# Softmax of the experts: adding EPS on GpSimd, and inverting the row sums of two steps with one VectorE instruction

## What was changed

Each row sum now gets its EPS in place from a GpSimd instruction, one for each step. VectorE no longer adds EPS; in every second step it inverts the sums of two steps (two neighbouring columns of all 128 partitions) with one reciprocal. GpSimd then scales two tiles one behind the other. As the reciprocal reads all 128 partitions of columns of which a 64-row tile fills half, GpSimd first sets all of `row_sum` to 1, and ScalarE's first exponent waits for that. After the last step GpSimd adds EPS once more and scales tiles 78 and 79.

```diff
+        sums_set = sem("b_sums_set")
...
             def scale(n):
...
-                pool.wait_ge(inverted, n + 1)
+                pool.wait_ge(inverted, n // 2 + 1)
...
-            def scale_last(b, e, i):
+            def add_eps(n):
+                total = row_sum[0:tile_rows[n % QT], n % STEPS // QT, n % QT:n % QT + 1]
+                pool.wait_ge(exp_done, n + 1)
+                nc.gpsimd.tensor_scalar(total, total, EPS, None, ALU.add).then_inc(eps_added, 1)
+                pool.wait_ge(eps_added, n + 1)
+
+            def scale_pair(b, e, i):
+
                 n = step_no(b, e, i)
                 if n > 0:
+                    add_eps(n - 1)
+                if n > 0 and n % 2 == 0:
+                    scale(n - 2)
                     scale(n - 1)
...
                 elif use == END[0] and b == batches - 1:
+                    add_eps(batches * STEPS - 1)
+                    scale(batches * STEPS - 2)
                     scale(batches * STEPS - 1)
...
-            over_segments(scale_last, k_hi_again)
+            nc.gpsimd.memset(row_sum[:, :, :], 1.0).then_inc(sums_set, 1)
+            pool.wait_ge(sums_set, 1)
+            over_segments(scale_pair, k_hi_again)
...
             def exponent(b, e, i):
                 n, rows = step_no(b, e, i), tile_rows[i]
+                if n == 0:
+                    act.wait_ge(sums_set, 1)
...
             def invert(n):
-                e, i = n % STEPS // QT, n % QT
-                rows = tile_rows[i]
-                inv = sum_inv[0:rows, e, i:i + 1]
-                dve.wait_ge(exp_done, n + 1)
-                nc.vector.tensor_scalar(inv, row_sum[0:rows, e, i:i + 1], EPS, None, ALU.add
-                                        ).then_inc(eps_added, 1)
+
+                m = n % STEPS
+                pair = slice(m - 1, m + 1)
                 dve.wait_ge(eps_added, n + 1)
-                nc.vector.reciprocal(inv, inv).then_inc(inverted, 1)
+                nc.vector.reciprocal(sum_inv[:, :, :].rearrange("p e i -> p (e i)")[:, pair],
+                                     row_sum[:, :, :].rearrange("p e i -> p (e i)")[:, pair]
+                                     ).then_inc(inverted, 1)
...
             def maximum(b, e, i):
...
-                if n > 0:
+                if n > 0 and n % 2 == 0:
                     invert(n - 1)
```

## The computation

```python
def _moe_ref(x, w_gate, wq, wk, wv, wo):      # x: 4 x 576 x 512, E = 4, Hd = 64
    ...                                        # w: softmax over the top 2 of 4 gates
    for e in range(E):
        q = x @ wq[e]
        k = x @ wk[e]
        v = x @ wv[e]
        scores = scale * (q @ k.transpose(0, 2, 1))
        causal = np.triu(np.ones((S, S), dtype=bool), 1)
        scores = np.where(causal, -1000000000.0, scores)
        scores = scores - scores.max(-1, keepdims=True)
        a = np.exp(scores)
        a /= a.sum(-1, keepdims=True) + 1e-09
        ye = a @ v @ wo[e]
        ...                                    # out += gate * ye
```

## The kernel as it stood

| | |
|---|---|
| median of 3 runs | 1203.11 us (1203.09 to 1205.3) |
| profiled execution, its own time | 1204.78 us |
| span of the profiled execution | 1203.0 us, mean granted TensorE clock 0.988 |
| busy over the span | TensorE 95%, weight loads 79%, VectorE 55%, ScalarE 45%, GpSimd 42% |
| busy from 650 to 700 us | TensorE 45.77, VectorE 34.25, ScalarE 29.56, GpSimd 13.90 us |
| busy from 700 to 750 us | TensorE 46.39, VectorE 30.29, ScalarE 28.50, GpSimd 13.59 us |

### One profiled run, no edit

The page is one execution under the profiler, slowest core; times in us unless marked ns, Lnnn a source line. Parts: engine busy times, 40 slices in busy tenths (PEclk is TensorE's granted clock), DMA queues, the critical chain, the costliest instruction groups (busy, mean ns, idle before and its releaser), DMA issues. The chain is left out here.

```text
span 1203.0 us, 19532 instructions
## 1 busy us (share of the span) xinstructions
PE 1142.0 (95%) x7232; PEld 955.8 (79%) x7232; DVE 664.0 (55%) x1500; ACT 543.8 (45%) x1131; POOL 503.9 (42%) x479
## 2 busy tenths in 40 slices
PE   6999999989999999998899989889999999999998
PEld 4777777767777877777778777579898989899896
DVE  4788877867888888867556666654121212122120
ACT  4666666555666666546564656633020201111010
POOL 5888899997888888733222222210000000000000
PEclk9999999999999999999999999989999999999999
DMA  8111111221121221003001010133100101010000
GB/s 202 60 57 54 53 54 54 60 60 33 58 60 60 60 60 41 21 4 137 1 1 41 1 41 27 41 111 95 53 1 4 50 1 52 0 52 0 27 1 27
DMA packets 47559, 54.56 MB, mean 45 GB/s; under 512 B 10992, under 2 KB 29424, under 8 KB 46960
## 3 DMA queue, kind: packets, MB, share of 16 engines
q1 hardware_dynamic: 47472, 53.42, 14.5%
HBM read 43.97 MB, written 9.44 MB: 44 GB/s over the span
## 5 line engine op out<-in xcount | busy, mean ns | idle before, releaser
L600 DVE TENSOR_REDUCE part_max<-psA 128x1 f32<-128x384 f32 x480 | 258.2, 556 | 66.6 <-PE psA L339 45.4
L529 ACT ACTIVATE pT<-psA 128x576 f32<-128x576 f32 x288 | 187.8, 653 | 166.0 <-PE psA L358 157.0
L251 POOL TENSOR_TENSOR pT<-pT 128x576 f32<-128x576 f32 x157 | 225.4, 1435 | 26.6 <-ACT pT L529 4.8
L339 PE MATMUL psA<-kT,qT 128*128 128x384 f32 x480 | 174.2, 387 | 12.9 <-DVE part_max L600 12.5
L372 PE MATMUL psA<-pT,v_raw 128*64 128x288 f32 x1152 | 153.8, 412 | 0.0
L1690 ACT ACTIVATE hid_hi<-psC 128x384 fp32r<-128x384 f32 x96 | 47.2, 492 | 197.7 <-PE psC L1615 197.7
L349 PE MATMUL psA<-qT,kT 128*128 128x288 f32 x576 | 132.7, 312 | 0.0
L1709 DVE SCALAR_TENSOR_TENSOR hid_lo<-psC,hid_hi 128x384 fp32r<-128x384 f32 x96 | 53.5, 557 | 137.5 <-ACT hid_hi L1690 137.5
L358 PE MATMUL psA<-qTm,kT 128*128 128x288 f32 x576 | 123.4, 296 | 0.2 <-ACT qTm L515 0.2
L339 PEld LDWEIGHTS psA<-kT,qT 128*128 128x128 f32 x480 | 88.0, 192 | 41.4 <-DVE part_max L600 22.8
L372 PEld LDWEIGHTS psA<-pT,v_raw 128*64 128x64 f32 x1152 | 76.9, 136 | 53.2 <-issue 6.4
(11 more groups left out here) (161 smaller groups left out, 1933.2 us busy)
## 6 DMA issues: line engine op xcount, KB each, us to landing
k_raw<-in_k SPq DMA_DIRECT2D x32, 288.0 KB, 2.9
v_raw<-in_v SPq DMA_DIRECT2D x32, 288.0 KB, 2.8
q_raw<-in_q SPq DMA_DIRECT2D x32, 256.0 KB, 3.3
w_raw<-in_moe_w_ch SPq DMA_DIRECT2D x1, 4096.0 KB, 13.9
u_rows<-x_all SPq DMA_DIRECT2D x16, 256.0 KB, 2.0
w_raw<-in_moe_w_ch SPq DMA_DIRECT2D x16, 256.0 KB, 2.7
u_first<-u_rows SPq DMA_DIRECT2D x3, 768.0 KB, 4.5
u_second<-u_rows SPq DMA_DIRECT2D x3, 768.0 KB, 4.7
```

What stands on the lines that cost most here:

```text
L251: nc.gpsimd.tensor_tensor(pT[:, KT, :], pT[:, KT, :], pT[:, j, :], ALU.add).then_inc(part_summed, 1)
L339: nc.tensor.matmul(maxes[n % 2][:, 0:PIECE], qT[h % 3][:, t * P:(t + 1) * P], kT[u][:, c * PIECE:(c + 1) * PIECE], start=True, stop=True). ...
L529: nc.scalar.activation(pT[:, j, :].rearrange("p (a c) -> p a c", a=2), scores[n % 2][:, :, 0:HALF], ACT.Exp, scale=0.5 * float(D) ** -0.5) ...
L600: nc.vector.tensor_reduce(part_max[u][:, t, c:c + 1], maxes[n % 2][:, 0:PIECE], AX.X, ALU.max).then_inc(max_freed[n % 2], 1)
```

## Timing with the edit

Change in run time: -0.28%.

The changed kernel takes 1200.66 us (median of 14 runs, 1198.33 to 1203.99), against 1203.44 us for the kernel before in the same comparison (14 runs). The ratio is 0.9972 with a 95% interval of 0.9961 to 0.9984: 0.28% faster. The prediction was 1203.4 us, no difference, with a range that began at 1201.0. A later comparison of the same two kernels gave 1199.85 against 1204.73 us, ratio 0.9958 (0.9943 to 0.9973).

What follows compares the result with a forecast made beforehand. TensorE was taken to set the pace in the experts' stage, busy 45.77 and 46.39 of 50 us. Terms of -1.8, +1.5 and +0.6 us summed to +0.3 us: 1203.4 us, range 1201.0 to 1206.6 us.

Steps and rivals of the forecast that it cites:

- The body: Experts' stage: less VectorE time before the subtraction shortens nine TensorE bank waits, 1.8 us likely gain, 2.5 us at most.
- The first batch: Experts' stage, first batch: its shorter steps bring new waits for GpSimd's scaling, 0.6 us added.
- The end: Last batch's end: older tile scaled only behind the last inversion, transposes 2.0 us late, 1.5 us passed on.

Runs made afterwards that it cites:

- second profile: The changed kernel run again with no edit, against the kernel before: 1199.85 us (6 runs), ratio 0.9958 (0.9943 to 0.9973).

## Review

### Why the prediction was wrong

The prediction summed a gain of 1.8 us in the body of the experts' stage, a loss of 1.5 us at its end and of 0.6 us in the first batch, and came to 1203.4 us and "no difference". The kernel became faster: 1200.66 against 1203.44 us, ratio 0.9972 (0.9961 to 0.9984), below the range's lower end of 1201.0. The step that failed is the size of the terms: the gain in the body was about 3 us and not 1.8, the two losses came to about 1 us (an estimate, below) in place of 2.1, and the granted clock, which gave back some of the time as well, was put at nothing. The times at equal clock below come from a fit over 120 runs of seven kernels.

**The main cause.** VectorE has less to do behind the maximum of each step and ahead of the subtractions that free TensorE's banks and of the next maximum, for which ScalarE's exponent waits (59 times, 66.8 us, in the kernel before); ScalarE's copies come behind the exponent. With that time put back on VectorE, and everything else of the change kept, the kernel took 1209.70 us instead of 1200.66 (6.5 us more at equal granted clock): the gain is gone. It is then slower than before by 5.9 us (1203.81 us beside it; 4.5 us at equal clock), although VectorE is as busy as before (665.7 and 664.0 us). What is left over is the rest of the change, of which the waits of the transposes for the scaling can be seen: 9.2 us, where the kernel before has 1.0. Part of it comes from the time put back, which makes the pairs' inversions later. The other way round, 0.37 us more on VectorE in each step of the unchanged kernel cost 14 us (1218.86 against 1204.73 us; 10.3 us at equal granted clock). So VectorE's time is on the path, although VectorE is busy only 55% of the span.

**The body: right mechanism, term too small.** The prediction counted TensorE's nine waits that end with VectorE's subtraction, 10.7 us, and took 1.8 us off them. They did fall by 1.8 us, to 8.9. What it left out is that the same in-order VectorE also stands behind ScalarE: TensorE's waits for ScalarE's copies of the transposed tiles fell from 3.4 to 2.0 us, and one wait ahead of a tile's scores from 2.3 to 2.0. With VectorE's time put back the copies' waits were 3.0 us, and with more of it in the kernel before 3.8, so most of this fall is VectorE's time too; one of the four waits stayed away with the time put back, and why is open. Together that is 3.5 us, and 2.9 us in a second profile (waits of 9.1, 2.4 and 2.0 us). In that second profile 172 us of the body took 2.7 us less than in before, with 6.8 us of it at the lower clock level in both. In 91 us of it, with the granted clock at 1.00 in both kernels, 90.95 us became 89.66. The term should have been about 3, not 1.8. That alone would have given 1202.2 us, within the range: the rest of the miss is below.

**The first batch: new waits, absorbed.** The prediction expected new waits for the scaling in the short steps and priced them at 0.6 us. They came, 1.80 and 1.68 us long, but the scores behind them had been waiting for the exponents anyway, 3.1 us in three waits of this batch, and these have gone. After the first wait the next scores started at 547.73 us (before 547.78), after the second 556.65 (before 556.81). The part as a whole took 0.55 us longer, with 6.8 us at the lower clock level in both. That is near the forecast, but not by what was forecast, as far as the runs show: the changed kernel had entered the part 0.60 us ahead and left it level with before (578.98 and 579.03 us), and with GpSimd adding EPS and no pairs, so with no such long waits for the scaling (the longest is 0.6 us), the part took 1.37 us longer.

**The end: right mechanism, size not settled.** It was forecast that the last pair is scaled only behind the last inversion and passes on 1.5 us. The transposes of tile 78 waited 1.60 us for GpSimd in place of 0.46, and the last 16 us of the steps took 1.95 us longer; but 3.4 us of them ran at the lower clock level in both profiles, and in before none did. The clock is not all of it: with VectorE's time put back no lower clock fell there, the same transposes waited 1.92 us, and this end took 2.52 us longer. With the last pair inverted and scaled apart the end took 0.69 us longer, so by these profiles the pair itself is at most some 1.3 us of it, and yet the kernel took 1200.58 us, no less (0.2 us less at equal clock, standard error 0.4). In time the last pair costs less than the forecast 1.5 us, and how much less is open. Together with the first batch: a gain of about 3 us in the body, and 2.0 us left at equal clock, leave about 1 us for both losses, an estimate.

**The granted clock, left out.** At equal mean granted clock (0.991) before stands at 1203.2 us and the changed kernel at 1201.2 us: 2.0 us, with a standard error of 0.3, are put down to the waits. The other 0.8 of the 2.8 us between the medians goes with the clock, or is noise. The mean clock was 0.9917 over 20 runs of the changed kernel and 0.9898 over 46 of before, at 0.78 us for each 0.001 about 1.5 us between their means (the 14 runs of before behind the 1203.44 us have no clock on record). One place of it can be seen, around the passage to the MLP: before ran 10.2 us at the lower of the two levels (1.2 GHz) there and the changed kernel 6.8 us, worth 1.0 us in both profiles. The 3.4 us more lie on the mixing products just ahead of the MLP, which follow an idle time of 2.1 us in both kernels. The same product, before and then changed (start us, us):

```profile
784.60 0.63 PE L1256 MATMUL psB<-mixed,V_hi 128*128 128x512 f32 x1
```

```profile
781.53 0.40 PE L1271 MATMUL psB<-mixed,V_hi 128*128 128x512 f32 x1
```

Whether the change causes this, or only shifts where the stretches fall, was not shown: the kernel with pairs alone had a mean of 0.9906, the one with EPS moved alone 0.9907, and the one with VectorE's time back 0.9891.

The Trainium skill, "TensorE: Matmul & The Clock Gate", section "HAM oscillation — how this bites in real kernels", counts the penalty of throttled time as half of that time. By it 0.001 of mean clock, which is 2.4 us at half rate here, would cost 1.2 us, an estimate; the runs show 0.78. In the place just named, 3.4 us less at half rate gave back 1.0 us and not 1.7, as the idle time behind those products was 0.5 us longer in the changed kernel (2.43 against 1.91 us); that this is so elsewhere was not shown.

**Which half of the change pays.** GpSimd adding EPS, with inversion and scaling left in every step, took 1200.37 us, as little as the whole change; the nine bank waits fell to 8.9 us with it, as in the whole change, and the copies' waits only from 3.4 to 3.2 us. The pairs with EPS left on VectorE took 1202.59 us, ratio 0.9993 (0.9975 to 1.0011), nothing measurable. The pairs bring waits for the scaling, which stand at 7.2 us in the whole change and 7.7 us with the pairs alone, against 1.2 us with EPS moved alone and 1.0 us before. Which waits make up the gain with EPS moved alone, 2.9 us at equal clock, is not shown in full: its bank and copy waits fell by 2.0 us together.

### What to carry to other kernels

Where engines work in order, the price of a short instruction is not read from the waits that its own result ends: add the waits for every engine that takes its release from the same engine, one step removed. An engine at 55% busy can be the one to relieve, and a scratch instruction added to it tells so directly. Joining two steps into one saves instructions and delays the older of the two; here the new waits came in the short steps and at the end of the last batch, and moving one instruction away without any joining gained as much, so try that first. And for a difference of 0.3% compare the runs at equal mean granted clock too: here it made 2.0 us out of 2.8.

### What was not expected of the hardware

VectorE's reciprocal takes as long on two columns as on one. Groups of the kernel before, then of the changed one, 540 to 770 us (busy us, mean ns, idle before):

```profile
L1444 DVE TENSOR_SCALAR moe_sum_inv<-moe_row_sum 128x1 f32<-128x1 f32 (+1 forms) x80 | 11.2, 140 | 0.0
L1447 DVE RECIPROCAL moe_sum_inv<-moe_sum_inv 128x1 f32<-128x1 f32 (+1 forms) x80 | 13.0, 162 | 2.7
```

```profile
L1461 DVE RECIPROCAL moe_sum_inv<-moe_row_sum 128x2 f32<-128x2 f32 x40 | 6.2, 156 | 4.0 <-POOL moe_row_sum L1096 3.9
L1096 POOL TENSOR_SCALAR moe_row_sum<-moe_row_sum 128x1 f32<-128x1 f32 (+1 forms) x80 | 17.0, 213 | 38.3 <-ACT moe_probs L1351 33.1
```

So half as many cost half: 6.2 us for 13.0. The Trainium skill, "VectorE: DVE Perf Modes", section "The TRN2 errata — SBUF-src ops pay a fixed extra latency per instruction", says that such operations carry a cost per instruction that does not grow with the operand; this trace agrees, 162 ns for one column and 156 for two. The moved addition takes 213 ns on GpSimd, where VectorE took 140, and VectorE now waits 3.9 us in all for it, which the prediction had not counted.

The price of VectorE's time is not one number: 6.5 us at equal clock between the changed kernel with and without it, in which VectorE's extra instructions ran for some 18 us, and 10.3 us at equal clock (14 us in the medians) for 24.5 us of extra instructions in the kernel before. A third or more of each was passed on.
